# Reordering the lead-in of a fused mLSTM and two-layer kernel: a recurrence operand one step sooner, and another order of weight splits, roundings and exponentials

**Profile.** The page is one execution under the profiler, slowest core; times in us unless marked ns, Lnnn a source line. Parts: engine busy times, 40 slices in busy tenths (PEclk is TensorE's granted clock), DMA queues, the critical chain, the costliest instruction groups (busy, mean ns, idle before and its releaser), DMA issues.

```text
span 825.7 us, 14869 instructions
## 1 busy us (share of the span) xinstructions
PE 818.5 (99%) x5251; PEld 813.6 (99%) x5251; DVE 625.1 (76%) x1466; ACT 493.9 (60%) x1096; POOL 280.5 (34%) x289
## 2 busy tenths in 40 slices
PE   9999999999999999999999999999999999999998
PEld 7899999999999999999999999999999999999998
DVE  5788698898897988987965786776777686867533
ACT  4789676776767767777648754444444444444433
POOL 2654332322222423211102354333434343333432
PEclk9989999999999999999999999999999999999999
DMA  7674544443653443436132300000000000000000
GB/s 241 226 234 139 163 116 108 107 124 93 156 152 86 138 107 107 110 104 156 32 106 71 106 2 5 27 4 27 4 27 4 26 4 25 5 27 4 21 6 25
DMA packets 23089, 66.58 MB, mean 81 GB/s; under 512 B 2886, under 2 KB 10214, under 8 KB 20454
## 3 DMA queue, kind: packets, MB, share of 16 engines
q1 hardware_dynamic: 22438, 64.18, 27.2%
q10 hardware_dynamic: 576, 1.44, 0.5%
HBM read 60.87 MB, written 4.03 MB: 79 GB/s over the span
## 4 chain that ended last, share of the span: by engine, by line
PE 95%; DMA 2%; DVE 1%; ACT 1%; issue 1%; POOL 0%; SPq 0%; DVEq 0%; POOLq 0%
PE hps L1030 43%; PE acc L1044 41%; PE att L954 5%; PE att L916 2%; PE att L945 2%; PE att L933 1%; DMA raw<-in_qk 1%; DVE gate L671 0%; PE acc L916 0%; DMA m_rows<-x 0%; POOL wout L421 0%; DMA x<-in_gates_ends 0%; PE att L959 0%; ACT win L540 0%; DVE x L726 0%
## 5 line engine op out<-in xcount | busy, mean ns | idle before, releaser
L1030 PE MATMUL hps<-xth,win 128*128 128x384 f32 x1280 | 350.2, 338 | 0.1
L1044 PE MATMUL acc<-wout,ghi 128*128 128x320 f32 x1536 | 345.5, 312 | 0.0
L1030 PE MATMUL hps<-xtl,win 128*128 128x384 f32 x768 | 259.4, 338 | 0.0
L1044 PEld LDWEIGHTS acc<-wout,ghi 128*128 128x128 f32 x1536 | 259.0, 189 | 0.0
L1044 PE MATMUL acc<-wout,glo 128*128 128x320 f32 x768 | 237.8, 310 | 0.0
L1030 PEld LDWEIGHTS hps<-xth,win 128*128 128x128 f32 x1280 | 230.8, 189 | 0.6 <-DVE xtl L734 0.5
L477 POOL TENSOR_TENSOR glo<-hact,ghi 128x384 fp32r<-128x384 f32 x128 | 134.4, 1050 | 210.1 <-ACT ghi L644 210.1
L1030 PEld LDWEIGHTS hps<-xtl,win 128*128 128x128 f32 x768 | 144.8, 189 | 0.0
L1044 PEld LDWEIGHTS acc<-wout,glo 128*128 128x128 f32 x768 | 144.5, 188 | 0.0
L641 ACT ACTIVATE hact<-hact 128x384 f32<-128x384 f32 x128 | 67.3, 526 | 116.8 <-DVE hact L884 116.8
L851 DVE TENSOR_TENSOR glo<-hact,ghi 128x384 fp32r<-128x384 f32 x128 | 75.6, 591 | 63.5 <-ACT hact L603 62.5
(11 more groups left out here) (146 smaller groups left out, 741.0 us busy)
## 6 DMA issues: line engine op xcount, KB each, us to landing
raw<-in_qk SPq DMA_DIRECT2D x20, 960.0 KB, 7.1
wts<-m_rows SPq DMA_DIRECT2D x24, 512.0 KB, 8.7
kvo<-in_kvo SPq DMA_DIRECT2D x21, 484.0 KB, 7.9
x<-in_w_all SPq DMA_DIRECT2D x12, 352.0 KB, 6.3
wts<-in_w_all SPq DMA_DIRECT2D x12, 352.0 KB, 3.0
q_of_three<-in_q_trios SPq DMA_DIRECT2D x20, 180.0 KB, 3.4
out_x<-hsum SPq DMA_DIRECT2D x16, 160.0 KB, 1.8
x<-in_w_all ACTq DMA_DIRECT2D x4, 352.0 KB, 6.0
```

The lines of the kernel that those rows point to most:

```text
L1030: last = nc.tensor.matmul(hps[t % 2][:, 0:NT], win[:, j, w, :], x[:, kk, :], start=(i == 0), stop=(i == len(parts) - 1))
L1044: last = nc.tensor.matmul(acc[u][:, 0:DM], g[t % GR][:, cols], wout[:, j, w, :], start=(j == 0 and i == 0), stop=(j == NF - 1 and i == 2))
```

**Timings so far.**

- time, median of 3 (range): 826.26 us (824.21 to 826.77)
- profiled execution: time, span: 827.41 us, 825.7 us
- TensorE busy: 818.5 us, 99% of the span
- VectorE busy: 625.1 us, 76%
- ScalarE busy: 493.9 us, 60%
- GpSimd busy: 280.5 us, 34%
- chain that ended last: TensorE 95%, DMA 2%, VectorE 1%, ScalarE 1%, issue 1%
- longest lines of that chain: first products 43%, second products 41%, product within a tile 5%
- TensorE's granted clock, whole span: 0.996

**Task.**

```python
for t in range(S):                                    # mLSTM
    m_new = np.maximum(f[t] + m, i[t])
    f_stab, i_stab = np.exp(f[t] + m - m_new), np.exp(i[t] - m_new)
    C = f_stab * C + i_stab * outer(v[t], k[t])
    n = f_stab * n + i_stab * k[t]
    y[t] = sigmoid(o_gate[t]) * (C @ q[t]) / max(abs(n @ q[t]), 1)
x = y.transpose(0, 2, 1, 3).reshape(B * S, H * D)     # 3072 x 320
h = x @ w_in                                          # 320 x 2048
x = np.maximum(h, 0) ** 2 @ w_out                     # 2048 x 320
h = x @ moe2_w_in
out = np.where(h > 0, h, np.exp(np.minimum(h, 0)) - 1) @ moe2_w_out
```

**Modification.**

- The splits of slices 0 to 3 come in one row ahead of the rounding of tile 0 on ScalarE, and those of slices 4 and 5 ahead of the exponentials of tile 3; the gate of tile 1 comes ahead of the exponentials of tile 2.
- Tile 1's transposes go to another PSUM bank (`hps[1]`), so they do not wait for tile 0's bank to be read.
- Tile 1's addition to its state moves from ahead of step 0 into step 0, on TensorE and on ScalarE; tile 2's transposes come ahead of three small transposes.
- On VectorE the reciprocal of tile 1's gate comes ahead of `finish(0)`.
- On GpSimd tile 3's weighed v is made in step 2, not in step 3, and tile 1's after tile 3's mask.
- The loads of weight slices 4 and 5 are issued ahead of those of tile 3.

```diff
-FIRST_STATES = {2: 2, 4: 3}
+FIRST_STATES = {0: 1, 2: 2, 4: 3}
...
         def x_bank(g):
-            return A0 if g < T else A2
+            return (A0, hps[1], A0)[g] if g < T else A2
...
@sync
-            for n in range(4):
+            for n in range(RING):
                 load_w(sp, n)
             load_qk(3)
             load_kvo(3)
             load_m(3)
-            for n in range(4, RING):
-                load_w(sp, n)
...
@gpsimd
             for n in range(EARLY):
                 if n == 4:
-                    make_wv(1)
                     mask(T)
                     keep_last(T)
+                    make_wv(1)
...
-                        if t == 3:
+                        if t == 2:
                             make_wv(T)
...
@scalar
+            out_gate(1)
             exponents(2, 0)
             exponents(2, 1)
-            out_gate(1)
             out_gate(2)
-            for n in range(2):
+            for n in range(4):
                 split_hi(n)
                 split_out_hi(n)
-            x_hi(0, 0, 0, A0)
-            for n in range(2, 4):
-                split_hi(n)
-                split_out_hi(n)
-            x_hi(1, 0, 1, A0)
-            first_state(0)
-            exponents(3, 0)
-            x_hi(2, 0, 2, A0)
-            exponents(3, 1)
-            first_state(1)
+            x_hi(0, 0, 0, x_bank(0))
             for n in range(4, EARLY):
                 split_hi(n)
                 split_out_hi(n)
+            exponents(3, 0)
+            x_hi(1, 0, 1, x_bank(1))
+            exponents(3, 1)
+            first_state(0)
+            x_hi(2, 0, 2, x_bank(2))
             out_gate(3)
...
@vector
             weigh(0)
             weigh(1)
+            gate_recip(1)
             finish(0)
             weigh(2)
-            gate_recip(1)
             finish(1)
-            x_lo(0, 0, 0, A0)
+            x_lo(0, 0, 0, x_bank(0))
             gate_recip(2)
             finish(2)
-            x_lo(1, 0, 1, A0)
-            x_lo(2, 0, 2, A0)
+            x_lo(1, 0, 1, x_bank(1))
+            x_lo(2, 0, 2, x_bank(2))
...
@tensor, in x1_transposed(g)
-                elif g < T:
-                    pe.wait_ge(s["xt_ready"], g)
-                else:
+                elif g == 2:
+                    pe.wait_ge(s["xt_ready"], 1)
+                elif g >= T:
...
             x1_transposed(1)
             state_added(0)
+            x1_transposed(2)
             pe.wait_ge(s["int_exp"], 1)
             nc.tensor.transpose(acc[2][:, 0:P], inner[:, 2, :], ident[:])
             nc.tensor.transpose(acc[2][:, P:P + 2 * R], ends[:, 2, :], ident[0:2 * R, 0:2 * R])
             nc.tensor.matmul(acc[2][0:D, 2 * P:3 * P], inner[:, 2, P - 1:P].broadcast_to([P, D]), ident[:], start=True, stop=True)\
                 .then_inc(s["int_ps"], 1)
-            x1_transposed(2)
-            state_added(1)
```

**Forecast.** TensorE was taken to bound the whole kernel, ScalarE the part where the change acts. 1.8 us of path plus 3.3 us of clock made 5.1 us, taken as 4.2 us: 822.0 us, range 819.8 to 825.3.

**Effect.** New time over old: 0.9979, so close to no change.

| | before | after |
|---|---|---|
| time, median (range), 19 runs each, side by side | 824.68 us (823.81 to 827.80) | 823.29 us (822.33 to 825.27) |
| ratio, 95% interval | | 0.9979 (0.9969 to 0.9989) |
| profiled execution: time, span | 827.41 us, 825.7 us | 822.70 us, 820.9 us |
| TensorE busy | 818.5 us | 813.0 us |

The kernel is faster by 0.21%, about 1.7 us (0.0021 times 824.7). The two profiled executions differ by 4.8 us of span, almost three times as much, so they must not be read as if they were the medians.

What follows compares the result with a forecast made beforehand.

Steps and rivals of the forecast that it cites:

- Who is the limit of tile 3's sum: Step 4: ScalarE's late copy of tile 2's state also holds the sum; the weighed v alone brings it forward some 0.3 us.
- Where TensorE and ScalarE would be: ScalarE in step 0 about 3 us earlier; first product about 35 us, tile 2's state near 47.3, tile 3's sum 47.5 to 48.
- The 1.8 us off the path: First term: tile 3's state sum in step 4, at 49.74 us before, reached near 47.5 to 48 us with little or no wait.
- The way to the other side: Earlier start leaves new holes (ScalarE on tile 3's mask, GpSimd on tile 2's v), clock falls earlier, stays low longer: 829 us.
- the second term: Behind step 4's idle time TensorE's clock was granted at 0.56 over 7.60 us; keeping it full gains 3.3 us.

**Why the prediction was right in its direction, and too large.**

The changed kernel takes 0.9979 (0.9969 to 0.9989) of the time before, 1.7 us less; forecast were 822.0 us (819.8 to 825.3) and a gain of 4.2 us on 826.26 us. The time, 823.29 us, lies in the range; the gain is 40% of the one forecast, and smaller than the 0.3% to which faster was given 0.72. That the time lies only 1.3 us from the forecast is in part luck: the forecast started from 826.26 us, the median of three, and the median of 19 is 824.68 us, 1.6 us lower, which made up for part of the gain that was too large.

**The main cause of the outcome.** Two things. First, the order of loads and of ScalarE's work lets ScalarE reach step 0 about 2.0 us earlier behind the start of tile 2's scores (22.4 us, against 24.4 to 25.0 us in three traces of the kernel before) and takes 0.75 to 1.1 us off the stretch from tile 2's scores to tile 3's transposes (44.15 us against 44.90 and 45.26 in the traces of the kernel before without a fall of the clock in step 4). What carries it is the early loading of weight slices 4 and 5: with these two loads put back alone, the kernel took 824.05 us instead of 823.29, its ratio went from 0.9979 (0.9969 to 0.9989) to 0.9993 (0.9981 to 1.0004), and ScalarE stood still for 2.78 us on slice 4. The wait is shown; that it costs most of the gain is likely, as these intervals overlap a little. Second, some executions of the kernel before lost up to 3.3 us to a fall of TensorE's clock behind an idle time in step 4, and none of the changed kernel gives a sign of it. 35 of 87 executions of the kernel before list a mean clock that such a fall would give, with a median of 826.16 us against 824.35 us for the others; of 19 of the changed kernel none does. Eight products of zeros in that idle time, the only edit, gave 0.9980 (0.9966 to 0.9994), and all 12 executions stayed below 826 us. In sizes: the 87 executions have a mean of 825.11 us, the 52 without the sign one of 824.21, and the changed kernel one of 823.50, so, as far as the sign holds, the falls are 0.9 us of the gain and the earlier work 0.7 us. The medians are 824.79, 824.35 and 823.29 us: there the falls are 0.4 us and the earlier work 1.1 us.

**Who is the limit of tile 3's sum: borne out in part.** The prediction said that the releaser named in the trace, GpSimd's weighed v, was half the story, and that ScalarE's late copy of tile 2's state was the limit. With the weighed v put back into step 3, and all the rest of the change kept, the kernel took 823.28 us, as fast as the changed one, so the gain doesn't hang on it. In the trace of the kernel before the weighed v was done at 49.69 us and the copy at 49.38 us, which leaves the 0.3 us that the prediction gave it. The weighed v a step sooner and nothing else took 824.41 us, 0.9988 (0.9974 to 1.0001), whose interval holds no gain as well as one of 2 us, so that run doesn't decide; a rival in which the two only help together isn't ruled out.

**Where TensorE and ScalarE would be: near in the numbers, by luck.** Tile 3's sum without a wait at "47.5 to 48 us" came at 47.74 us, tile 2's state ready "near 47.3 us" came at 47.3 us, the first product at "about 35 us" came at 34.33 us. But the profiled execution of the changed kernel started tile 2's scores 1.4 us earlier than that of the kernel before (14.12 against 15.50 us), for a load that the change doesn't touch. Taken from there, tile 3's sum came 0.6 us earlier and not 1.8 us or more (33.62 against 34.24 us), ScalarE entered step 0 2.0 us earlier and not 3 us, and the first product came only 0.6 us earlier (20.21 against 20.83 us), because ScalarE, after 2.12 us of waiting for tile 3's m, did both halves of its exponentials and tile 0's state ahead of tile 2's rounding. The 1.8 us off the path were therefore too many: from tile 2's scores to tile 3's transposes the traces without a fall in step 4 give 0.75 to 1.1 us. The way to the other side that the prediction named came about in part: the changed kernel left a new idle time of 1.68 us ahead of the first product, and behind it its trace is at half rate from 35.3 to 38.9 us (a granted clock of 0.50 from 36 to 38 us). With the weighed v put back the trace shows an idle time of 1.58 us there and no half rate behind it, and the same stretch takes 43.15 us, 1.0 us less. How often the changed kernel pays this isn't known.

**The step that failed: the second term, a loss of 3.3 us by the clock behind the idle time in step 4, taken as if each execution paid it.** The size was right for the trace that it was read from, and wrong for the median. That trace belongs to an execution of 827.41 us, above the whole range of the three times that stood beside it (824.21 to 826.77). Two further traces of the same kernel (824.49 and 824.98 us) have waits of 0.59 us and of 0.37 us (weight loads) ahead of the same sum, and a clock of 1.00 behind it. Judged by the mean clocks, about a fifth of the executions (16 of 87, median 827.61 us) paid the whole term and another fifth (19 of 87) a part. The prediction subtracted a loss of the worst fifth from a median that mostly didn't contain it.

**What the change left.** With tile 2's rounding ahead of the second half of tile 3's exponentials, the first product came 1.24 us earlier behind the scores, and the kernel took 822.66 us, 0.9969 (0.9958 to 0.9980) of the time before. Tile 1's state sum was no dearer where it had been, ahead of step 0: put back there, the kernel took 822.89 us. Both intervals overlap that of the changed kernel. The new bank for tile 1's transposes (without it 823.51 us) and the earlier gate of tile 1 (without it 823.69 us) bought nothing that the times can show; without either, tile 2's transposes were still done before ScalarE took up the rounding of tile 2.

**Still open.** Why products go to full rate anywhere from about 34 to 41 us in executions of nearly the same instructions, and what the executions of the changed kernel at 825.0 to 825.3 us met, for which there is no trace.

**What to carry to other kernels.**

Before a stall of one trace is counted as a term of the sum, compare the time of the profiled execution with the spread of the unprofiled ones: if it is above them all, the stall may be paid by a few executions only, and a second trace of the unchanged kernel settles it. Measure two traces from a common mark behind the last load that the change doesn't touch, not from zero; here the start alone moved by up to 2.3 us (13.2 to 15.5 us). When an in-order load queue stands on a wait, what lies behind it is late whatever its own data need: moving two loads ahead of such a wait was worth more, by the ratios, than the new bank, the earlier gate and the earlier weighed v together, though each ratio is known only to about 0.0012.

**What the runs showed of the hardware.**

- The recorded clock can be wrong in the early part of a trace. The profile of the kernel before gives a granted clock of 1.00 from 26 to 50 us, while two 128x384 products took 1.01 us at 36.33 us and 0.51 us at 38.45 us; its third trace gives 1.00 throughout, with two such products taking 0.82 us at 40.30 us. The changed kernel's trace gives 0.50 for 26 to 31 us, which fits its rows. The durations of equal products are the better witness. The Trainium skill says under "TensorE: Matmul & The Clock Gate", Seeing it yourself, that these events have been seen to be unreliable on trn2; this agrees.
- The time at which the products reach full rate differs between executions: 37.9, 39.4 and 40.9 us in three of the same kernel. The Trainium skill says under "TensorE: Matmul & The Clock Gate", What's actually happening, that the number of slow products at the start varies from run to run; this agrees, and here it costs more than its own microseconds, as it decides whether a later idle time exists at all.
- An idle time of 1.44 us on TensorE (1.76 us by its weight loads) was followed by half rate in the first trace of the kernel before and one of 1.68 us in the trace of the changed kernel; one of 1.58 us at the same place was followed by none in the trace with the weighed v put back (clock 1.00 from 34 to 64 us). So behind an idle time of that length TensorE ran at half rate for 3.6 to about 7 us in two executions, and not at all in a third. For the kernel before, filling the idle time took the slow executions away; for the changed kernel it isn't shown that the idle time is the cause.
